# Attention with score tiles cut 288 + 288, the second tile first, and the output copy on VectorE

### What is the reference?

```python
def _attn_ref(q, k, v, tau):                 # q, k, v: (4, 8, 576, 64)
    scores = scale * np.matmul(q, k.transpose(0, 1, 3, 2))
    thresh = np.max(scores, axis=-1, keepdims=True) - tau
    scores = np.where(scores >= thresh, scores, -1000000000.0)
    scores = scores - np.max(scores, axis=-1, keepdims=True)
    attn = np.exp(scores)
    attn = attn / (np.sum(attn, axis=-1, keepdims=True) + 1e-09)
    return np.matmul(attn, v).astype(np.float32)

    x = np.ascontiguousarray(attn_out.transpose(0, 2, 1, 3)).reshape(B * S, H * D)   # 2304 x 512
    x = _moe_ref(x=x, **moe_kwargs)           # 8 experts, one for each row
    return _moe2_ref(x=x, **moe2_kwargs)      # gated feed-forward, 1536 wide
```

### Which lines change?

- The 576 keys of a tile are computed as 288 and 288 columns, no longer as 512 and 64. The tiles stand in PSUM so that each half lies in a bank of its own (FIRST_AT = 224, SECOND_AT = 1248).
- The second tile of a unit is computed, reduced, exponentiated, masked and transposed ahead of the first, with a semaphore of its own for its scores.
- The exponentials of the two tiles of a unit are interleaved, element by element. The 64 last keys of both tiles lie next to each other as 128 columns, the fifth chunk; the values of those keys are laid out to match on the host.
- VectorE copies the outputs of a unit from PSUM, between its two masks; ScalarE did it before.

The diff:

```diff
--- before.py
+++ after.py
@@ -109,6 +109,8 @@
 V_CHUNKS = 6
 P_COLS = 2 * MAIN + 128
 SECOND_MAIN = 1536
+FIRST_AT = PSUM_BANK - HALF
+SECOND_AT = 3 * PSUM_BANK - HALF
 O_COLS = D + EXPERTS
 PER_COUPLE = 9
 COUPLES = PAIRS // 2
@@ -158,7 +160,7 @@
 
 
 def tile_scores(scores, g):
-    at = 0 if g % 2 == 0 else SECOND_MAIN - TAIL
+    at = FIRST_AT if g % 2 == 0 else SECOND_AT
     return scores[g // 2 % 2][:, at:at + SEQ]
 
 
@@ -233,7 +235,7 @@
 
         kt_hi = sb("kt_hi", [128, 2, 2 * SEQ], F32R)
         kt_lo = sb("kt_lo", [128, 2, 2 * SEQ], F32R)
-        expo = sb("expo", [128, 2, 2 * SEQ])
+        expo = sb("expo", [128, 2, SEQ, 2])
         prob_t = sb("prob_t", [128, 2, P_COLS])
         o_sb = [sb_hole("o_sb0", [128, TILES, O_COLS]), sb_above("o_sb1", [128, TILES, O_COLS])]
         back = sb("back", [128, 2, 2, O_COLS])
@@ -276,7 +278,7 @@
         s_k_hi, s_k_scaled = sem("s_k_hi"), sem("s_k_scaled")
         s_q_hi, s_split = sem("s_q_hi"), sem("s_split")
         s_back = sem("s_back")
-        s_scores = sem("s_scores")
+        s_scores, s_second_scores = sem("s_scores"), sem("s_second_scores")
         s_max = sem("s_max")
         s_thr = sem("s_thr")
         s_exp = sem("s_exp")
@@ -313,7 +315,7 @@
             return back_ps(u, 2 * O_COLS + n)[:, 2 * O_COLS:2 * O_COLS + n]
 
         tau_ps = scores[1][:, SECOND_MAIN:SECOND_MAIN + 1]
-        factors_ps = scores[0][:, PSUM_BANK + 128:PSUM_BANK + 128 + 2 * EXPERTS]
+        factors_ps = scores[0][:, FIRST_AT + SEQ:FIRST_AT + SEQ + 2 * EXPERTS]
 
         def loaded(p):
             return 16 * (p // 2 + 1)
@@ -458,12 +460,12 @@
                 if p == 0:
                     if t == 1:
                         pe.wait_ge(s_split0, 4)
-                    elif t in (4, 8):
-                        pe.wait_ge(s_half, 2 if t == 4 else 3)
-                elif t in (0, 4, 8):
-                    pe.wait_ge(s_split, 4 * (p - 1) + (2 if t == 0 else 4))
+                    elif t in (4, 5, 8):
+                        pe.wait_ge(s_half, 3 if t == 8 else 2)
+                elif t in (0, 1, 4, 5, 8):
+                    pe.wait_ge(s_split, 4 * (p - 1) + (2 if t < 2 else 4))
                 if u >= 2:
-                    pe.wait_ge(s_pt_sb, 2 * (u - 2) + 2)
+                    pe.wait_ge(s_pt_sb, 2 * (u - 2) + 2 - slot)
                 if t < 8:
                     side, i = t // 4, t % 4
                     todo = [((MAIN + 256) * side + 128 * i, SEQ * side)]
@@ -482,29 +484,32 @@
 
             def unit_scores(u):
 
-                scores_tile(2 * u, ((0, MAIN),))
-                scores_tile(2 * u + 1, ((MAIN, SEQ), (0, MAIN)))
+                scores_tile(2 * u + 1, ((0, HALF), (HALF, SEQ))).then_inc(s_second_scores, 1)
+                scores_tile(2 * u, ((0, HALF),))
                 if u == 2:
                     pe.wait_ge(s_emb_2, 1)
                 elif u >= 3:
                     pe.wait_ge(s_o_t, u - 2)
                 if u >= 4:
                     pe.wait_ge(s_o_sb, u - 3)
-                scores_tile(2 * u, ((MAIN, SEQ),)).then_inc(s_scores, 1)
+                scores_tile(2 * u, ((HALF, SEQ),)).then_inc(s_scores, 1)
 
             def score_cols(u, slot, key0, key1):
 
-                at = key0 if slot == 0 else (SECOND_MAIN + key0 if key0 < MAIN else SECOND_MAIN - TAIL)
+                at = (FIRST_AT, SECOND_AT)[slot] + key0
                 return scores[u % 2][:, at:at + key1 - key0]
 
-            def probs_t(g):
-
-                u, slot = g // 2, g % 2
-                pe.wait_ge(s_prob, g + 1)
-                first, to = (0, 0) if slot == 0 else (MAIN, SECOND_MAIN - 128)
-                for c in range(4 if slot == 0 else KEY_CHUNKS):
+            def probs_t(u, slot):
+
+                pe.wait_ge(s_prob, 2 * u + 2 - slot)
+                to = (0, SECOND_MAIN)[slot]
+                for c in range(4):
                     last = nc.tensor.transpose(scores[u % 2][:, to + 128 * c:to + 128 * (c + 1)],
-                                               expo[:, u % 2, first + 128 * c:first + 128 * (c + 1)], ident[:])
+                                               expo[:, u % 2, 128 * c:128 * (c + 1), slot], ident[:])
+                if slot == 1:
+                    pe.wait_ge(s_prob, 2 * u + 2)
+                    tails = expo[:, u % 2, MAIN:SEQ, :].rearrange("p k s -> p (k s)")
+                    last = nc.tensor.transpose(scores[u % 2][:, SECOND_MAIN - 128:SECOND_MAIN], tails, ident[:])
                 last.then_inc(s_pt, 1)
 
             def embeddings_scale():
@@ -524,16 +529,16 @@
             nc.tensor.matmul(tau_ps, ones[0:1, :], emb_sb[0:1, FEAT + 1:FEAT + 2],
                              start=True, stop=True).then_inc(s_tau, 1)
             keep_warm(FILLERS[1], scores[1][:, 0:PSUM_BANK], qt[:, 1, :])
-            scores_tile(0, ((0, HALF), (HALF, MAIN), (MAIN, SEQ)))
+            scores_tile(0, ((0, HALF), (HALF, SEQ)))
             embeddings_scale()
-            scores_tile(1, ((MAIN, SEQ), (0, MAIN))).then_inc(s_scores, 1)
+            scores_tile(1, ((0, HALF), (HALF, SEQ))).then_inc(s_scores, 1)
             keep_warm(FILLERS[2], scores[1][:, 0:PSUM_BANK], qt[:, 0, :])
             unit_scores(1)
             for u in range(UNITS):
-                probs_t(2 * u)
+                probs_t(u, 1)
                 if u == UNITS - 1:
                     turn_back(pe, u - 2)
-                probs_t(2 * u + 1)
+                probs_t(u, 0)
                 if u >= 1:
                     values(pe, u - 1)
                 if 2 <= u < UNITS - 1:
@@ -545,40 +550,25 @@
         def _(act):
             def exp_tile(g):
                 u, slot = g // 2, g % 2
-                act.wait_ge(s_max, g + 1)
+                act.wait_ge(s_max, 2 * u + 2 - slot)
                 if u >= 2:
                     act.wait_ge(s_pt, 2 * (u - 2) + 2)
-                nc.scalar.activation(expo[:, u % 2, SEQ * slot:SEQ * (slot + 1)], tile_scores(scores, g), ACT.Exp,
+                nc.scalar.activation(expo[:, u % 2, :, slot], tile_scores(scores, g), ACT.Exp,
                                      bias=neg_max[:, g % 4, 0:1]).then_inc(s_exp, 1)
 
             def transposed_out(g):
                 u, slot = g // 2, g % 2
-                act.wait_ge(s_pt, g + 1)
+                act.wait_ge(s_pt, 2 * u + 2 - slot)
                 if u >= 2:
                     act.wait_ge(s_o, u - 1)
                 src = slice(0, MAIN) if slot == 0 else slice(SECOND_MAIN - 128, SECOND_MAIN + MAIN)
                 dst = slice(0, MAIN) if slot == 0 else slice(MAIN, P_COLS)
                 nc.scalar.activation(prob_t[:, u % 2, dst], scores[u % 2][:, src], ACT.Copy).then_inc(s_pt_sb, 1)
 
-            def outputs_out(u):
-
-
-                act.wait_ge(s_o, u + 1)
-                if 1 <= u < UNITS - 1:
-                    act.wait_ge(s_turned, u)
-                if u % PER_COUPLE != TAILS_AT:
-                    last = nc.scalar.activation(o_t[:, u % 2, :], made_ps(u), ACT.Copy)
-                else:
-                    if u == TAILS_AT:
-                        act.wait_ge(s_tails, 1)
-                    for side in range(2):
-                        rows = slice(D * side, D * (side + 1))
-                        last = nc.scalar.activation(tails_t[rows, :, TAIL * side:TAIL * (side + 1)],
-                                                    made_ps(u)[rows, :].rearrange("p (a t) -> p a t", a=2), ACT.Copy)
-                last.then_inc(s_o_t, 1)
-
             def turned_out(u):
                 act.wait_ge(s_turned, u + 1)
+                if u == UNITS - 3:
+                    act.wait_ge(s_o, u + 2)
                 tiles = unit_tiles(u)
                 if u == RANKS_AT:
                     nc.scalar.activation(early.place[:].rearrange("p t e -> p (t e)"), spare_ps(u, TILES * EXPERTS),
@@ -650,17 +640,15 @@
             nc.scalar.activation(kt_hi[:, 0, keys], k_raw[:, 0, keys], ACT.Copy, scale=k_scale[:]).then_inc(s_k_hi, 1)
             act.wait_ge(s_k_hi, 1)
             nc.scalar.activation(k_raw[:, 0, keys], k_raw[:, 0, keys], ACT.Copy, scale=k_scale[:]).then_inc(s_first_scaled, 1)
+            exp_tile(1)
             exp_tile(0)
-            exp_tile(1)
             for u in range(UNITS):
-                transposed_out(2 * u)
+                if u + 1 < UNITS:
+                    exp_tile(2 * u + 3)
+                transposed_out(2 * u + 1)
                 if u + 1 < UNITS:
                     exp_tile(2 * u + 2)
-                transposed_out(2 * u + 1)
-                if u + 1 < UNITS:
-                    exp_tile(2 * u + 3)
-                if u >= 1:
-                    outputs_out(u - 1)
+                transposed_out(2 * u)
                 if u >= 2:
                     turned_out(u - 2)
                 for p in range(1, PAIRS):
@@ -671,7 +659,6 @@
                         weights_hi(c, HI_AT[c].index(u))
                 if u in SQUARES_AT:
                     square(SQUARES_AT.index(u))
```

(43 more changed lines are left out.)

### What does the profiler show before the change?

The page is one execution under the profiler, slowest core; times in us unless marked ns, Lnnn a source line. Parts: engine busy times, 40 slices in busy tenths (PEclk is TensorE's granted clock), DMA queues, the critical chain, the costliest instruction groups (busy, mean ns, idle before and its releaser), DMA issues.

```text
span 1058.3 us, 19692 instructions
## 1 busy us (share of the span) xinstructions
PE 1041.9 (98%) x6895; PEld 922.6 (87%) x6896; DVE 535.0 (51%) x1008; ACT 476.3 (45%) x874; POOL 303.1 (29%) x337
## 2 busy tenths in 40 slices
PE   8999999999999999999999999999999999999998
PEld 6888888887788788888888899999999999999997
DVE  7777777777776855554362563223323223223222
ACT  7777776886677545444252541212212212212212
POOL 7977877664542322221111100100100100100101
PEclk9999999998999999999999999999999999999999
DMA  5424324413121584662451330100100100100000
GB/s 175 151 103 165 112 74 163 135 66 124 66 83 34 205 294 163 226 215 96 172 209 41 111 120 30 61 1 1 60 1 1 60 0 0 60 0 1 30 1 30
DMA packets 39003, 96.27 MB, mean 91 GB/s; under 512 B 3272, under 2 KB 5960, under 8 KB 38928
## 3 DMA queue, kind: packets, MB, share of 16 engines
q1 hardware_dynamic: 32864, 73.93, 20.4%
q0 software_dynamic: 5904, 21.26, 5.8%
q10 hardware_dynamic: 160, 0.08, 0.0%
HBM read 80.31 MB, written 14.95 MB: 90 GB/s over the span
## 4 chain that ended last, share of the span: by engine, by line
PE 90%; issue 3%; DVE 3%; ACT 2%; POOL 1%; DVEq 1%; DMA 0%; ACTq 0%; POOLq 0%
PE hb L1537 14%; PE yp L1507 10%; PE hp L1485 10%; PE hp L1555 9%; PE scores L477 9%; PE gp L1537 7%; PE vp L1537 7%; PE scores L393 6%; PE scores L506 6%; PE xb L1555 5%; PE scores L415 2%; PE hb L1500 1%; ACT prob_t L561 1%; PE xb L1473 1%; PE scores L401 1%
## 5 line engine op out<-in xcount | busy, mean ns | idle before, releaser
L701 DVE SCALAR_TENSOR_TENSOR expo<-scores,thresh,expo 128x576 f32<-128x576 f32 x144 | 117.7, 818 | 38.4 <-ACT expo L551 29.0
L1460 POOL DMA_INDIRECT out<-stage,out_row x18 | 17.5, 974 | 398.0 <-ACT stage L1757 394.7
L561 ACT ACTIVATE prob_t<-scores 128x512 f32<-128x512 f32 (+1 forms) x144 | 93.7, 651 | 66.0 <-PE scores L506 65.8
L685 DVE TENSOR_REDUCE neg_max<-scores 128x1 f32<-128x576 f32 x144 | 101.8, 748 | 32.2 <-PE scores L477 32.2
L477 PE MATMUL scores<-kt_hi,qt 128*128 128x64 f32 (+2 forms) x321 | 104.3, 340 | 6.5 <-ACT prob_t L561 6.4
L551 ACT ACTIVATE expo<-scores,neg_max 128x576 f32<-128x576 f32 x144 | 107.1, 744 | 6.4 <-DVE neg_max L685 6.4
L1537 PE MATMUL hb<-f_xt_hi,w_hi 128*128 128x384 f32 x288 | 97.4, 338 | 0.0
L1537 PE MATMUL hb<-f_xt_hi,w_lo 128*128 128x384 f32 x288 | 96.6, 335 | 0.0
L1537 PE MATMUL hb<-f_xt_lo,w_hi 128*128 128x384 f32 x288 | 96.5, 335 | 0.0
L477 PE MATMUL scores<-kt_lo,qt 128*128 128x64 f32 (+2 forms) x321 | 89.4, 336 | 0.0
L506 PE MATMUL scores<-ident,expo 128*128 128x128 f32 x648 | 87.9, 281 | 0.7 <-DVE expo L701 0.7
(11 more groups left out here) (334 smaller groups left out, 2507.3 us busy)
## 6 DMA issues: line engine op xcount, KB each, us to landing
stage<-in_moe_w SPq DMA_DIRECT2D x18, 1024.0 KB, 6.2
stage_more<-in_moe_w SPq DMA_DIRECT2D x14, 1024.0 KB, 7.4
q_raw<-in_q SPq DMA_DIRECT2D x30, 320.0 KB, 5.3
k_raw<-in_k SPq DMA_DIRECT2D x32, 288.0 KB, 4.3
v_in<-in_v SPq DMA_DIRECT2D x16, 384.0 KB, 3.1
ys<-y_out POOLq DMA_DIRECT2D x21, 256.5 KB, 3.4
stage<-in_moe_w_val SPq DMA_DIRECT2D x3, 1024.0 KB, 5.3
rows<-ys POOLq DMA_DIRECT2D x3, 769.5 KB, 5.2
```

Source lines behind the costliest of these rows:

```text
L561: nc.scalar.activation(prob_t[:, u % 2, dst], scores[u % 2][:, src], ACT.Copy).then_inc(s_pt_sb, 1)
L685: V.tensor_reduce(neg_max[:, g % 4, 0:1], tile_scores(scores, g), AX, ALU.max, negate=True).then_inc(s_max, 1)
L701: V.scalar_tensor_tensor(probs, tile_scores(scores, g), thresh[:, g % 4:g % 4 + 1], probs, ALU.is_ge, ALU.mult, accum_out=sums[:, p % 2, r ...
```

### How long did it take before?

| what | before |
|---|---|
| time, median of 3 runs (lowest to highest) | 1058.46 us (1056.92 to 1060.88) |
| the profiled execution: time, span | 1060.08 us, 1058.3 us |
| granted TensorE clock, mean | 0.997 |
| TensorE matmul busy | 1041.9 us (98% of the span) |
| TensorE weight load busy | 922.6 us (87%) |
| VectorE busy | 535.0 us (51%) |
| ScalarE busy | 476.3 us (45%) |
| GpSimd busy | 303.1 us (29%) |

### Faster or slower?

The kernel now needs 3.8% more time.

The changed kernel takes 1100.36 us (median of 4, 1099.74 to 1103.64) against 1059.09 us for the kernel before in the same runs: 1.0385 times as long, 95% interval 1.0369 to 1.0401. The forecast was 1043.5 us.

What follows compares the result with a forecast made beforehand. TensorE was taken to bound attention; 0.2 to 0.25 us less per unit gives 14 to 18 us over about 70 units, routing units give back 1 or 2: 1058.5 - 15 = 1043.5 us, range 1034 to 1057.

Steps and rivals of the forecast that it cites:

- What bounds attention before: Attention: TensorE is the bound, one unit of two score tiles taking 4.01 us in the chain of waits, all matmuls.
- The saving on the scores, 0.25 to 0.32 us a round: Attention's eight score matmuls on TensorE: 0.96 to 1.03 us instead of 1.28, so 0.25 to 0.32 us less per unit.
- the forecast 0.12 to 0.13: TensorE's score matmuls: one of 288 columns should cost 0.12 to 0.13 us, from a rate of 0.45 ns per column.
- 18 to 23 us: TensorE in attention: it needs 18 to 23 us less over 72 units, not all of which will arrive.
- VectorE's round of about 3.7 us, level with TensorE: VectorE in attention: 3.4 us of work with the output copy, plus starts and waits, about 3.7 us, as TensorE's new 3.7.
- 3.8 us a unit in all: Attention: 3.8 us expected per unit, a gain of 0.2 to 0.25 us, 14 to 18 us over about 70 units.
- the exponential's wait: VectorE in attention: it already waits for ScalarE's exponential, 0.43 us per unit, 17.3 us in 40 units.
- The head start of 0.5 us for the maximum: Attention: second tile first, its scores signalled early, starts the maximum about 0.5 us sooner, about paying for the output copy.
- The rival named in the forecast, strided exponentials: Attention: every-second-element access slows engines; masks 20% longer, 0.33 us per unit, round over 4.1, about 1066 us; slower: 0.09.

### Why was the prediction wrong?

**The main cause.** The change lengthened a ring of waits between VectorE and ScalarE to 4.53 us in a round (one unit of two tiles), where TensorE needs about 3.9. Two copies matter here: the output copy takes a unit's output out of PSUM, and the turned copy does so again after TensorE has turned the output back. The output copy, now on VectorE, waits until ScalarE has finished the turned copy of an earlier unit, and the turned copy is the last of these that ScalarE does in a round: maximum, exponential, transposed copy, exponential, transposed copy, turned copy, output copy, mask, maximum. With the output copy put back on ScalarE and all else of the change kept, the kernel took 1056.35 instead of 1100.36 us, and the ring that was left measured 3.56 us. With the copy left on VectorE, waiting for the same, but behind both masks instead of between them, it took 1060.35 us. The new order of the tiles has a share in it: it puts a transposed copy of 0.61 us between ScalarE's last exponential and the turned copy. With the output copy alone moved, in the kernel before and its order, the kernel took 1080.46 us, and the rounds without an addition (see the second cause) took 4.0 to 4.2 us and not 4.53. No run has the new order without the interleaved exponentials, so the two are not told apart.

**What bounds attention before: right.** TensorE set the round at 4.01 us, and the transposes and value matmuls kept their number and nearly their time (1.05 us instead of 1.04 for nine transposes).

**The saving on the scores, 0.25 to 0.32 us a round: too large.** Where TensorE bound again (copy on ScalarE, additions left out) the eight score matmuls took 1.17 us instead of 1.28, 0.11 us less. A matmul of 288 columns came every 0.13 us, at the top of the forecast 0.12 to 0.13 (the rate that the forecast used, 0.45 ns a column, gives 0.13; its lower end had no row), which makes 1.04 to 1.07 us for eight; the other 0.1 us goes, by the times in the trace, to a wait of the last two for the turned copy. The old tail of 64 columns had come late enough for that copy, the new last part of 288 does not. The best kernel of this study, 1052.88 us, is 0.70% faster than the kernel before, where 18 to 23 us, about 2%, were reckoned for TensorE; and 3.5 of its 8 us come from the additions left out, which are no part of the change.

**VectorE's round of about 3.7 us, level with TensorE, and 3.8 us a unit in all: the step that failed.** The round took 4.53 us. The forecast added up VectorE's work, 3.1 us and 0.25 to 0.3 us for the copy, and allowed for the exponential's wait. The copy was sized rightly (292 ns) and the work does fit: with both copies on VectorE, 0.3 us more work a round, the time was 1062.90 us. What was missed is the wait that came with the copy. The diff replaces the output copy's wait for the turn back (TensorE) by one for the turned copy (ScalarE); the mask behind the copy inherits it, and the next maximum from the mask. The length that counts was that of the ring across both engines, not the sum of either. The head start of 0.5 us for the maximum, which was to pay for the copy, had no row; it could pay nothing here, since the maximum waited for the scores only 1.7 us in all (32.2 us before).

**Why the copy waits.** The output of one unit and the turned output of the one before it stand in one bank, at columns 512 and 640 of a unit's scores. The Trainium skill, page "PSUM — Partial Sum Buffer", section "PSUM bank collisions raise a hardware error", says that ScalarE and VectorE may not read one bank on the same partitions at the same time, even in different columns, and that the chip doesn't hold either back. No run here lets the two meet, so nothing here shows it. Before, ScalarE did both copies and its own order kept them apart.

**The second cause.** Of the 41 us, about 14 us hang on 15 small additions of 1e-9 to the row sums, which take 170 ns undisturbed. In the changed kernel their median is 1114 ns, and their sum 14.8 us against 4.1 us before. With the addition left out the changed kernel took 1085.91 us, ratio 1.0247 instead of 1.0385. The kernel before was not run without it, but there the rounds that hold one take 4.03 us (median), no more than the usual 4.01, so little could be gained. In the changed kernel the additions come at another time against GpSimd's work, and the fourteen long ones end when its subtraction ends. The Trainium skill, page "SBUF — State Buffer", section "SBUF: two separate sides", says that VectorE and GpSimd share one pair of ports, which a VectorE instruction in a two-port mode or with two SBUF inputs, or one of GpSimd, holds for its whole length while the other waits. The trace agrees for the addition: one ended at 41.19 us, GpSimd's subtraction at 41.16. The trace doesn't show in which mode an instruction ran; the reciprocal of the same size was not held up (at most 218 ns).

**The rival named in the forecast, strided exponentials: wrong mechanism.** It had 1066 us from masks 20% longer. The masks took 815 ns against 818. Only the exponentials are longer, 796 against 744 ns, and with the output copy on ScalarE, where they are on the way too, the kernel is no slower than before (1056.35 us). In the ring of 4.53 us the two of them can add 0.1 us at most. The loss came on the side of that rival and was more than five times as large (41 us where the rival had 7.5), by a cause that the forecast had not named.

**Split of the loss.** From the first threshold to the last, attention took 353.4 us instead of 313.4. Of these 40.0 us, 18.8 lie in the 56 rounds without an addition and 21.1 in the fifteen with one. Leaving the additions out took 14.1 us from the fifteen and nothing from the 56, so about 26 us are the ring and 14 us the additions. The copy's place decides both: put back on ScalarE it was worth 44 us with the additions in place, and with them left out 1085.91 - 1052.88 = 33 us. Against that stands what the rest of the change gains over the kernel before: 1060.10 - 1056.35 = 3.75 us.

### What carries over to other kernels?

When work moves to another engine, look at what it waits for there, and what stands behind it in that engine's order: everything behind inherits the wait. Follow the ring once round all engines in the old timeline with the new wait in it, and compare its length with the round of the bounding engine; a ring can set the round though each of its engines is busy for less than 80% of the time (VectorE 44.42 and ScalarE 39.04 of 60 us here, in the changed kernel). Such a copy goes behind the work that others wait for, not ahead of it: here that was worth 40 us.

### What did the runs show of the hardware that was not expected?

- VectorE's small additions from SBUF to SBUF (128x9, 170 ns) took up to 1239 ns in the changed kernel, and all fourteen long ones ended 0.02 to 0.03 us behind a GpSimd instruction with two inputs. In the kernel with the copy back on ScalarE one of 0.62 us ended so behind a conversion with one input. The reciprocal of the same size never took more than 218 ns, and took over none of the wait when the additions were left out, though it ran in the midst of GpSimd's subtraction.
- An exponential that writes every second element takes 796 instead of 744 ns on ScalarE; its scores lie otherwise in PSUM too, and no run has the one without the other, so which of the two costs it stays open. A mask that reads and writes every second element takes no longer (815 against 818 ns), and the nine transposes of such data take 1.05 instead of 1.04 us.
